# Turning the probabilities of an attention step on VectorE instead of TensorE

**Profiler page.** How to read it: one execution, slowest core, us unless ns; L and a number is a source line. 1 busy time by engine, 2 the same in 40 slices (tenths; PEclk the granted TensorE clock), 3 DMA queues, 4 the chain that set the end, 5 groups by cost and what they waited for, 6 DMA issues and landing times.

```text
span 636.7 us, 8561 instructions
## 1 busy us (share of the span) xinstructions
PE 619.4 (97%) x3168; PEld 523.3 (82%) x3168; DVE 224.2 (35%) x515; ACT 236.8 (37%) x524; POOL 195.2 (31%) x212
## 2 busy tenths in 40 slices
PE   4999999999999999999999999999999999999997
PEld 3988788888888888888888888788888888888886
DVE  3489635243435443423331111863122212221112
ACT  3577564544444644443454445511111111111110
POOL 7445234343434343333667777400000000000000
PEclk9999999999999999999999999999999999999999
DMA  5544333342323242222545455100000100010001
GB/s 133 127 119 95 106 87 99 84 116 82 100 83 100 82 107 61 77 71 68 142 142 146 143 139 147 51 0 1 1 0 1 66 0 0 0 66 1 1 0 66
DMA packets 81590, 46.38 MB, mean 73 GB/s; under 512 B 39953, under 2 KB 72209, under 8 KB 81553
## 3 DMA queue, kind: packets, MB, share of 16 engines
q1 hardware_dynamic: 81264, 45.89, 26.1%
q10 hardware_dynamic: 288, 0.00, 0.0%
HBM read 42.73 MB, written 3.15 MB: 72 GB/s over the span
## 4 chain that ended last, share of the span: by engine, by line
PE 90%; DVE 4%; issue 2%; DMA 1%; ACT 1%; POOL 1%; ACTq 0%; DVEq 0%
PE ps L566 27%; PE ps L568 27%; PE ps L567 27%; PE ps L658 4%; PE ps L636 3%; DVE probs L1157 1%; PE ps L576 1%; PE ps L785 1%; PE ps L582 1%; PE ps L588 1%; DMA limits<-in_n_local 1%; POOL w_lo_a L504 1%; DVE qT_lo L1167 1%; DMA stage<-in_moe_w_ch 0%; ACT probs L921 0%
## 5 line engine op out<-in xcount | busy, mean ns | idle before, releaser
L504 POOL TENSOR_TENSOR w_lo_a<-stage,w_hi_a 128x512 fp32r<-128x512 f32 x94 | 121.8, 1317 | 168.5 <-ACT w_hi_a L887 167.8
L566 PE MATMUL ps<-xT_hi,w_hi_a 128*128 128x512 f32 (+1 forms) x240 | 96.6, 403 | 0.9 <-DVE xT_lo L1221 0.5
L566 PE MATMUL ps<-w_hi_a,hT_hi 128*128 128x512 f32 x232 | 94.0, 405 | 0.0
L568 PE MATMUL ps<-xT_hi,w_lo_a 128*128 128x512 f32 (+1 forms) x240 | 93.9, 391 | 0.0
L567 PE MATMUL ps<-xT_lo,w_hi_a 128*128 128x512 f32 (+1 forms) x240 | 93.4, 389 | 0.0
L568 PE MATMUL ps<-w_hi_a,hT_lo 128*128 128x512 f32 x232 | 90.8, 391 | 0.0
L567 PE MATMUL ps<-w_lo_a,hT_hi 128*128 128x512 f32 x232 | 90.7, 391 | 0.0
L1025 ACT ACTIVATE hT_hi<-ps 128x512 fp32r<-128x512 f32 x36 | 21.5, 598 | 170.2 <-PE ps L568 170.2
L1328 DVE SCALAR_TENSOR_TENSOR hT_lo<-ps,hT_hi 128x512 fp32r<-128x512 f32 x36 | 24.9, 691 | 149.4 <-ACT hT_hi L1025 149.4
L1236 DVE SCALAR_TENSOR_TENSOR hT_lo<-ps,hT_hi 128x512 fp32r<-128x512 f32 x48 | 33.2, 691 | 120.8 <-ACT hT_hi L957 120.8
L957 ACT ACTIVATE hT_hi<-ps 128x512 fp32r<-128x512 f32 x48 | 28.7, 598 | 113.0 <-PE ps L568 113.0
(11 more groups left out here) (105 smaller groups left out, 987.0 us busy)
## 6 DMA issues: line engine op xcount, KB each, us to landing
stage<-in_moe_w_ch SPq DMA_DIRECT2D x120, 256.0 KB, 2.9
q_raw<-in_q SPq DMA_DIRECT2D x12, 256.0 KB, 3.1
k_raw<-in_k SPq DMA_DIRECT2D x12, 256.0 KB, 3.1
vt<-in_v SPq DMA_DIRECT2D x12, 256.0 KB, 3.3
out<-x SPq DMA_DIRECT2D x12, 256.0 KB, 2.1
stage<-in_moe_w_tok SPq DMA_DIRECT2D x6, 256.0 KB, 2.8
gain<-in_moe_g_ln SPq DMA_DIRECT2D x1, 256.0 KB, 5.0
limits<-in_n_global ACTq DMA_DIRECT2D x1, 1.0 KB, 3.3
```

Of the source, the lines that this page charges most:

```text
L504: nc.gpsimd.tensor_tensor(w_lo(u), stage[:, u % 3, :], w_hi(u).bitcast(F32), ALU.subtract).then_inc(split, 1)
L566: pe.matmul(dst, a_hi, b_hi, start=first, stop=False)
L568: return pe.matmul(dst, a_lo, b_hi, start=False, stop=last)
```

**Starting point.**

- median of 3 runs: 637.14 us (635.31 to 637.21)
- the profiled execution: 638.45 us, its span 636.7 us
- TensorE busy: 619.4 us, 97%
- VectorE busy: 224.2 us, 35%
- ScalarE busy: 236.8 us, 37%
- GpSimd busy: 195.2 us, 31%
- TensorE in the chain that ended last: 90%
- granted TensorE clock: 1.00 of full speed

**Task.**

```python
scores = scale * np.matmul(q, k.transpose(0, 1, 3, 2))
is_global = pos[None, :] < int(n_global)                # 8
is_local = (rel >= 0) & (rel < int(n_local))            # rel = query - key, 96
keep = is_global | is_local
scores = scores + bias[None, :, :, :]
scores = np.where(keep, scores, -1000000000.0)
scores = scores - np.max(scores, axis=-1, keepdims=True)
a = np.exp(scores)
a = a / (np.sum(a, axis=-1, keepdims=True) + 1e-09)
attn = np.matmul(a, v)                                  # then x = attn, heads side by side
xn = (x - mu) / np.sqrt(var + 1e-06) * g_ln
x = x + np.maximum(xn @ w_ch1, 0.0) @ w_ch2             # 512 -> 2048 -> 512
u = x + (np.maximum(x^T @ w_tok1, 0.0) @ w_tok2)^T      # 768 -> 256 -> 768, per batch
out = u + np.maximum(u @ w_ch1', 0.0) @ w_ch2'          # 512 -> 1536 -> 512
```

**Change tried.** In the 29 steps of the rounds TensorE's four transposes (two in a first tile) and ScalarE's copy are gone; VectorE transposes blocks of 32 by 32 from `probs` to `probsT`, two or four blocks in one instruction. Blocks that the masks make zero are left as they are in `probsT`. In VectorE's order the turning stands ahead of `relu_lo`, and `center_tile` moves behind `add_bias`. In the steps before the rounds TensorE still transposes. For a first tile `probs` and `probsT` use the second half of their columns and slots.

```diff
             def turn_probs(g):                      # TensorE, now in the first 19 steps alone
 
                 pe.wait_ge(probs_ready, g + 1)
-                if g > ALONE:
-                    wait_extra(g - 1)
-                elif g >= 2:
+                if g >= 2:
 
                     pe.wait_ge(probsT_ready, g - 1)
                 m = 1 if (g // PAIRS) % T == 0 else 2
                 for a in range(2):
-                    for j in range(m):
-                        mm = pe.transpose(ps[:, t_bank(g), (a * m + j) * P:(a * m + j + 1) * P],
+                    for j in range(2 - m, 2):
+                        mm = pe.transpose(ps[:, t_bank(g), (2 * a + j) * P:(2 * a + j + 1) * P],
                                           probs[:, g % 2, a, j * P:(j + 1) * P], ident[:])
...
                 if r == 0:
 
-                    turn_probs(g)
                     scores(g + 1)
                     hidden1(r)
                     values(g)
                     continue
-                if r == 1:
-
-                    turn_probs(g)
                 if r < ROUNDS:
                     hidden1(r)
-                if r > 1 and g < STEPS:
-                    turn_probs(g)
                 if r >= 1:
                     outward1(r - 1, range(CT // 2))
...
                 if g < STEPS + PAIRS:
-                    if g >= STEPS:
-                        wait_extra(g - 1)
+                    wait_extra(g - 1)
                     extra(g)
...
                 relu_hi(r)                          # ScalarE
-                if 0 < r < STEPS - ALONE:
-                    copy_turned(g)
...
+            def turn_probs(g):                      # VectorE
+
+                dve.wait_ge(probs_ready, g + 1)
+
+                dve.wait_ge(pv_done, g - 1)
+                first = (g // PAIRS) % T == 0
+                flat = probs[:, g % 2].rearrange("p a (j c) -> p (a j) c", c=P)
+                for i in range(P // GLOB):
+                    for kb in range(i + 1 if first else P // GLOB):
+
+                        slots = slice(1, 4, 2) if first or 0 < kb <= i else slice(0, 4, 2) if kb > i else slice(0, 4)
+                        queries, keys = slice(i * GLOB, (i + 1) * GLOB), slice(kb * GLOB, (kb + 1) * GLOB)
+                        turned = V.transpose(probsT[keys, g % 2, slots, queries], flat[queries, slots, keys])
+                turned.then_inc(probsT_ready, 1)
...
                 if g % PAIRS == 0 and g <= STEPS:
                     finish_tile(g // PAIRS - 1)
-                    center_tile(g // PAIRS - 1)
                 if r == 0:
 
                     add_bias(g + 1)
+                if g < STEPS:
+                    turn_probs(g)
                 relu_lo(r)
                 if 0 < r < STEPS - ALONE - 1:
                     add_bias(g + 1)
+                if g % PAIRS == 0 and g <= STEPS:
+                    center_tile(g // PAIRS - 1)
```

More of the change, by code:

```diff
@@ L655, in values @@
                     h = 2 * pair + a
[L656 to L659, removed]
+                    for j in range(2 - m, 2):
+                        tile = n - 1 + j
+                        mm = pe.matmul(ps[:, o_bank(n), h * D:(h + 1) * D], probsT[:, g % 2, 2 * a + j, :],
+                                       vt[:, tile % 3, h * D:(h + 1) * D], start=j == 2 - m, stop=j == 1)
                 mm.then_inc(pv_done, 1)
@@ L918, in exponents @@
                 for a in range(2):
-                    y = probs[:, g % 2, a, 0:w]
+                    y = probs[:, g % 2, a, W - w:W]
                     h = 2 * (g % PAIRS) + a
@@ L929, in copy_turned @@
                     act.wait_ge(pv_done, g - 1)
-                m = 2 if (g // PAIRS) % T == 0 else 4
-                nc.scalar.copy(probsT[:, g % 2, 0:m, :],
-                               ps[:, t_bank(g), 0:m * P].rearrange("p (n q) -> p n q", n=m)
+                kept = slice(1, 4, 2) if (g // PAIRS) % T == 0 else slice(0, 4)
+                nc.scalar.copy(probsT[:, g % 2, kept, :],
+                               ps[:, t_bank(g), :].rearrange("p (n q) -> p n q", n=4)[:, kept, :]
                                ).then_inc(probsT_ready, 1)
@@ L1146, in add_bias @@
                 dve.wait_ge(scores_ready, g + 1)
-                if g >= 2:
+                if 2 <= g < ALONE + 2:
                     dve.wait_ge(probs_turned, g - 1)
@@ L1156, in add_bias @@
                     h = 2 * (g % PAIRS) + a
-                    r = V.tensor_tensor_reduce(probs[:, g % 2, a, 0:w], ps[:, s_bank(g), a * w:(a + 1) * w],
+                    r = V.tensor_tensor_reduce(probs[:, g % 2, a, W - w:W], ps[:, s_bank(g), a * w:(a + 1) * w],
                                                (pen0 if first else pen)[:, h, :], 1.0, HUGE, ALU.add, ALU.min,
```

**Outcome.** The edit cost 0.79% of the run time.

| | before | changed |
|---|---|---|
| median | 637.17 us (635.31 to 637.54, 4 runs) | 642.47 us (640.95 to 643.77, 4 runs) |
| ratio, 95% interval | | 1.0079 (1.0064 to 1.0094) |
| the profiled execution | 638.45 us, span 636.7 | 640.95 us, span 638.5 |
| TensorE in the chain that ended last | 90% | 66% |
| VectorE busy | 224.2 us, 35% | 329.6 us, 52% |

The change made the kernel slower by 0.8%, 5.3 us. The 108 transposes are gone from TensorE, and yet nothing was won.

A forecast was written before the change was run, and what follows sets the result against it. TensorE was taken to bound the rounds, with VectorE staying ahead: 637.1 - 11.9 (transposes removed) + 1 (late rounds) = about 626 us, 8 times in 10 between 621 and 635.

The forecast's parts named there:

- What TensorE wins: TensorE's queue in the rounds: 108 transposes removed over 29 steps, 0.44 us per four, a gain of 11.9 us.
- The price of the turning: VectorE's added 16 small transposes per full step: 4 x 0.25 + 12 x 0.18 = 3.2 us.
- the instructions of the bias: VectorE's bias rows, 0.38 us for 256 elements, 0.25 for 128; basis for 0.12 us fixed plus 0.13 per 128.
- The slack: VectorE fills 6.5 of the new 7.5 us round; rounds finishing a tile or ending a chunk lose 1 us altogether.
- The way to the other side: Small transposes at 0.35 us each: VectorE needs 8.9 us per 7.5 us round, ending near 663 us; chance slower 0.13.

**Why the prediction was wrong.**

Forecast were 626 us, 11.9 us won on TensorE and 1 us lost again; measured were 642.5 us, 5.3 us above the kernel before.

**What TensorE wins: right, a little low.** The forecast priced four transposes by the distance between the starts around them, 0.44 us, and came to 11.9 us. With half of the turning left out the kernel took 624.4 us against 637.3: 12.9 us; with all 16 transposes, each written to the group of partitions that it reads, it was 14.0. Most of what lies above 11.9 is in the second rounds of the tiles, which shrank from 8.22 to 7.51 us, more than 0.44.

**The price of the turning: the step that failed.** The forecast took 0.25 us for a transpose of 128 elements and 0.18 for one of 64, from the instructions that add the bias, 3.2 us for a step. Measured in the changed kernel were 0.31 and 0.25 us from start to start, 4.24 for a step. With 12 transposes in place of 16, same order, the turning took 3.24 us and the kernel 627.2 us. So had the price been right, the time would have been about as foretold; 1.0 us a step too little, over 25 steps and four shorter ones, turned a gain of 10 us into a loss of 5. The main cause of the outcome is this price: 16 small transposes in VectorE's in-order queue that do not overlap, 4.24 us a step in place of 3.2. With all 16 kept, but each writing to the group of 32 partitions that it reads, so that only every fourth changes its group, a step took 2.77 us and the kernel 623.7 us against 637.7.

**Why the instructions of the bias misled.** They were long ones of 128 partitions, all starting at the same partition, and these overlap: 0.42 us of duration at 0.38 us each. Of the changed kernel's transposes each changes the group of its output, of its input or of both, and each starts only when the one before has ended. The Trainium skill, VectorE: DVE Perf Modes, section on two Vector instructions with no wait between them, states this as a model: an instruction whose input starts in another quadrant (a group of 32 partitions) than the last input read from that memory, or its output in another than the last output written there, is held until all earlier ones have finished. The traces agree, for transposes of 64 elements: in the changed kernel 0.25 us from start to start; in the kernel that writes each block to the group it reads, 0.12 to 0.13 within a group, and 0.20 where the group changes, just over the 0.19 that the one before lasts.

**The slack: nearly right at the foretold price, gone at the real one.** The forecast said that VectorE would fill 6.5 of 7.5 us, with a few tenths lost in rounds that finish a tile, 1 us in all. With 12 transposes, 3.24 us a step, the kernel won 10.2 us in place of the 12.9 that it won with 8: 2.7 us lost, not 1. A gain taken 1 us too low hid more than half of that miss in the sum. At 4.24 us the round that closes a tile holds 8.4 us of VectorE's work, and the turning of the next step stands behind that and behind 1.4 us of the queries' low part. Its values then waited 0.9 to 1.6 us; over the rounds the matmuls of the values waited 10.1 us, their weight loads 17.2. With the turning put ahead of that low part, same price and same work, the kernel took 631.1 us against 637.3 and the weight loads waited 3 times in place of 16. So of the loss of 18 us the order gives back 11, and 7 not; the right price gives back 15 with the order left as it was. The two are not shares of one sum: the loss needed a turning that was dear and a queue that put it last. An average of 84% busy says too little about an in-order queue whose work is uneven.

**The clock: not foreseen, and a part of the loss.** In the changed kernel's trace TensorE is granted less than full speed in two places, each within about 1.3 us of the end of a wait of 1.6 us (87.9 to 89.4 us, 213.6 to 215.1):

```profile
core 0: us, PE busy (x), PEclk, DMA share, GB/s
90.00:94.00 4.00, 4.00 (x16) 0.57 0.08 28
216.00:220.00 4.00, 4.00 (x16) 0.57 0.05 17
```
```profile
217.01 0.63 PE L567 MATMUL ps<-xT_lo,w_hi_a 128*128 128x512 f32 x1
217.44 0.63 PE L568 MATMUL ps<-xT_hi,w_lo_a 128*128 128x512 f32 x1
217.86 0.63 PE L566 MATMUL ps<-xT_hi,w_hi_a 128*128 128x512 f32 x1
```

There matmuls of 512 columns follow every 0.43 us in place of 0.23, about the lower of the two levels, 1.2 GHz in place of 2.4. By an estimate from these rows two stretches of 4 us at 0.57 cost 2 x 4 x 0.43 = 3.4 us. The kernel before shows none in its rounds. That the waits bring the low clock on is read from their order in time, and from the runs: with half of the turning left out, and with 12 transposes, both stretches are gone with the long waits. No run held the waits and changed the clock. The two stretches lie in the two rounds of 10.9 us and explain most of what these are longer than the others with a wait, 8.7 to 9.0. Together with the 10.1 us for which the matmuls waited that is 13.5 of some 18 us; the rest was not traced to single waits.

**The way to the other side** that the forecast named was right in kind (transposes too dear, VectorE too full), but it asked for 0.35 us each and full saturation for a loss. 0.265 us on average was enough, since the waits come in single rounds long before VectorE is full on average.

**What stays open.** The 16 transposes of a full step have 16 different pairs of input and output group, so in any order each differs from the one before in at least one of the two. If a change of either holds an instruction, as the trace of the changed kernel shows for both, another order can't make them overlap; this is argued, no other order was run. A way to the right result with fewer changes of group wasn't tried.

**What to carry to other kernels.**

When work moves from the engine that bounds to one that idles, price the new instructions by their distance from start to start as they will really follow each other: small VectorE instructions that change their group of 32 partitions with each one didn't overlap here, 0.25 us in place of 0.13. Then lay the receiving engine's queue out over the heaviest pair of rounds, not over the average, and ask which instruction the bounding engine will wait for: putting that one first was worth 11 us here at the same work. If it still waits, the granted clock can add its part: here an estimated 3.4 us.

**What the runs showed of the hardware that wasn't expected.**

- Four transposes of 128 partitions turned 64 blocks of 32 by 32 in 0.88 us; 16 of 32 partitions turned 40 blocks in 4.24 us. The time goes by the instruction, its elements in a partition and whether it overlaps the one before, and not by the number of blocks.
- 16 instructions of the same sizes took 2.77 us when only every fourth changed its group of partitions, 4.24 us when each did. A change of the output's group alone was enough, and so was one of the input's (0.25 and 0.24 us from start to start); a block read from and written to one group cost the same 0.25 us when the instruction before it had used another.
- A lower clock doesn't follow each wait: in the changed kernel a wait of 1.8 us that ended at 73 us and one of 1.6 us that ended at 205.8 left it at full speed; in the kernel whose turning stood ahead of the queries' low part a wait of 1.8 us at the first of these places was followed by 0.84 from 72 to 76 us and 0.73 from 76 to 80.
